# Attention and two mixtures of experts on one core: where the output's zeros, the noise, the last first-layer weights and the G copies are issued

**Profile.** The page is one execution under the profiler, slowest core; times in us unless marked ns, Lnnn a source line. Parts: engine busy times, 40 slices in busy tenths (PEclk is TensorE's granted clock), DMA queues, the critical chain, the costliest instruction groups (busy, mean ns, idle before and its releaser), DMA issues.

```text
span 650.0 us, 15639 instructions
## 1 busy us (share of the span) xinstructions
PE 552.1 (85%) x5340; PEld 341.5 (53%) x5341; DVE 346.0 (53%) x593; ACT 259.2 (40%) x559; POOL 241.2 (37%) x203
## 2 busy tenths in 40 slices
PE   4889999998787566641599999999999999999992
PEld 3789889997354243330254454545455445544440
DVE  5367787775621016847666655666555666321220
ACT  2577788873210002202134443434434344433440
POOL 2465545546000000012145454544455445544221
PEclk9789999997798777775599999999999999999996
DMA  5689999632999999995245564545464553333332
GB/s 142 209 223 249 267 270 261 169 93 64 332 340 400 395 400 408 404 367 129 44 99 117 84 147 84 133 76 124 84 143 81 123 101 52 52 50 39 45 48 32
DMA packets 92635, 111.81 MB, mean 172 GB/s; under 512 B 33216, under 2 KB 58720, under 8 KB 92592
## 3 DMA queue, kind: packets, MB, share of 16 engines
q1 hardware_dynamic: 80624, 87.27, 41.8%
q0 software_dynamic: 11584, 22.89, 21.3%
q10 hardware_dynamic: 384, 1.05, 0.8%
HBM read 87.27 MB, written 21.82 MB: 168 GB/s over the span
## 4 chain that ended last, share of the span: by engine, by line
PE 71%; DMA 14%; SPq 6%; DVE 4%; issue 2%; ACT 1%; POOL 0%; DVEq 0%; ACTq 0%; POOLq 0%
PE ps L931 44%; DMA arena<-in_moe_w_dram 13%; SPq L422 5%; PE ps L656 4%; PE ps L922 4%; PE ps L668 4%; PE ps L701 4%; PE ps L672 4%; PE ps L731 3%; PE ps L712 2%; PE ps L687 2%; PE ps L875 1%; DMA out_dram<-comb,arena 1%; DVE arena L1510 1%; DVE stat L1480 1%
## 5 line engine op out<-in xcount | busy, mean ns | idle before, releaser
L931 PE MATMUL ps<-arena 128*128 x1320 | 301.1, 382 | 4.0 <-issue 2.7
L931 PEld LDWEIGHTS ps<-arena 128*128 128x128 f16 x1320 | 126.1, 98 | 144.1 <-issue 12.2
L1545 DVE SCALAR_TENSOR_TENSOR arena<-ps,arena 128x1024 f16<-128x1024 f32 x55 | 67.3, 1224 | 143.6 <-ACT arena L1121 143.6
L1121 ACT ACTIVATE arena<-ps 128x512 f16<-128x512 f32 x110 | 59.7, 594 | 138.3 <-PE ps L922 138.3
L615 POOL DMA_INDIRECT out_dram<-arena x27 | 49.6, 1838 | 75.4 <-ACT arena L1133 40.7
L606 POOL DMA_INDIRECT arena<-slot_rows,zeros x55 | 56.6, 1029 | 54.7 <-DMA arena<-slot_rows,zeros 21.9
L615 POOL DMA_INDIRECT out_dram<-logits,arena x14 | 26.8, 1913 | 51.5 <-ACT logits L1133 34.2
L615 POOL DMA_INDIRECT out_dram<-comb,arena x14 | 24.0, 1717 | 36.8 <-DMA out_dram<-logits,arena 20.3
L1510 DVE SCALAR_TENSOR_TENSOR arena<-arena,stat 128x2048 f16<-128x2048 f32 x16 | 37.4, 2342 | 0.0
L1130 ACT ACTIVATE small<-arena,stat 128x1 f32 (+1 forms) x55 | 16.2, 294 | 51.9 <-PE ps L931 43.9
L922 PEld LDWEIGHTS ps<-small,arena 128*128 x440 | 29.5, 98 | 13.8 <-issue 1.0
(11 more groups left out here) (242 smaller groups left out, 765.4 us busy)
## 6 DMA issues: line engine op xcount, KB each, us to landing
arena<-in_moe_w_dram SPq DMA_DIRECT2D x20, 2048.0 KB, 21.0
arena<-in_moe_w_dram SPq DMA_DIRECT2D x12, 1024.0 KB, 6.9
arena<-in_moe_w_dram SPq DMA_DIRECT2D x24, 512.0 KB, 3.3
out_dram<-zeros POOLq DMA_DIRECT2D x2, 3200.0 KB, 17.8
arena<-in_q_dram SPq DMA_DIRECT2D x16, 384.0 KB, 4.7
arena<-in_k_dram SPq DMA_DIRECT2D x16, 384.0 KB, 5.4
arena<-in_v_dram SPq DMA_DIRECT2D x32, 176.0 KB
arena<-arena SPq DMA_DIRECT2D x8, 128.0 KB
```

Source lines behind the costliest of these rows:

```text
L931: last = mm(psY[par], hT[par][:, ph, c, :], W2[:, bass.ds(expert, 1), pw, c, :].rearrange("p o n -> p (o n)"), start=(c == 0 and ph == 0 a ...
L1121: nc.scalar.activation(hT[par][:, 0, 4 * n:4 * n + 4, :].rearrange("p c n -> p (c n)"), psH[par][:, n, :], ACT.Relu).then_inc(relu_act, 1)
L1545: V.scalar_tensor_tensor(out=hT[i % 2][:, 1].rearrange("p c n -> p (c n)"), in0=psH[i % 2].rearrange("p a n -> p (a n)"), scalar=0.0, in1= ...
```

**Old kernel.**

| | before |
|---|---|
| median of 3 runs | 652.79 us (649.62 to 653.08) |
| profiled execution: its own time, its span | 652.11 us, 650.0 us |
| mean granted TensorE clock | 0.919 |
| busy: TensorE, VectorE, ScalarE, GpSimd | 85%, 53%, 40%, 37% |
| bytes moved by DMA | 111.81 MB, mean 172 GB/s |
| chain of waits: TensorE, DMA, SyncE's queue, VectorE | 71%, 14%, 6%, 4% |

**Computes.**

```python
# attention: q, k, v (4, 8, 768, 64), windows of 16 + 32 + 8 keys and 8 memory keys
x = attention(q, k, v, mem_k, mem_v)            # -> (3072, 512)

# soft mixture: 8 experts, 4 slots each, w1 (8, 512, 1024), w2 (8, 1024, 512)
logits = x @ phi
d = softmax(logits, over tokens); slot_input = d.T @ x
slot_out[e] = relu(slot_input[e] @ w1[e]) @ w2[e]
x = softmax(logits, over slots) @ slot_out      # -> (3072, 512)

# sparse mixture: two experts of 8 for each token, weights w1b, w2b
noisy = x @ w_gate + log1p(exp(x @ w_noise)) * noise
top2, top2_w = best two of noisy, softmax over the two
out = zeros(3072, 512)
for e in range(8):
    h = relu(x[mask] @ w1b[e])
    out[mask] += top2_w * (h @ w2b[e])
```

**Modification.** Five things. The zeros of the output go out in four DMAs (quarters of each partition's rows) that GpSimd issues in attention's last batch and behind it, not in two after attention. The noise is loaded by SyncE in the last batch's second step, into a buffer of its own. All eight w1b are issued before the first W2; before, the eighth stood behind it. The sixteen copies of G16 to Gs are issued by three queues (six SyncE, five ScalarE, five GpSimd; before, eight and eight), GpSimd's behind its first two gathers. And TensorE's first tile starts `down` when the first half of W2's low part is there, and waits for the second half before the chunks that use it.

```diff
--- before.py
+++ after.py
@@ -74,6 +74,7 @@
         iota16 = sb("iota16", [P, P], F16)
         entry16 = sb("entry16", [P, NT * 2, 2], F16)
         pid = sb("pid", [P, 2])
+        noise_in = sb("noise_in", [P, NT * E])
         ps = ctx.enter_context(nc.psum_tensor("ps", [P, 8, 512], F32))
 
         def at(slot, start, size):
@@ -138,7 +139,7 @@
         dflat = at(11, 3072, NT * NS)
         lgT = at(11, 3072, NT * NS)
         nl, tmp, oh0 = [grid(lflat, i) for i in range(3)]
-        noise_sb = grid(at(11, SLOT - 256, RT), 0)
+        noise_sb = grid(noise_in, 0)
 
         noise_q, nl_q, tmp_q = [x.rearrange("p (j n t) e -> p n t j e", j=4, n=2) for x in (noise_sb, nl, tmp)]
         oh1, sel, pos, nl2 = [grid(dflat, i) for i in range(4)]
@@ -191,6 +192,13 @@
         G16 = at(9, E * FQ, E * FQ).bitcast(F16).rearrange("p (a e n) -> p a e n", a=2, e=E)
 
         Gs = at(10, 0, SLOT).bitcast(F16).rearrange("p (j e n) -> p j e n", j=4, e=E)
+
+        SPREAD = [[(0, 0), (0, 1), (0, 2), (0, 3), (2, 0), (2, 1)], [(1, 0), (1, 1), (1, 2), (1, 3), (3, 0)],
+                  [(2, 2), (2, 3), (3, 1), (3, 2), (3, 3)]]
+
+        def spread_g(r, j):
+            return (Gs[r * Q:(r + 1) * Q, j].rearrange("p e n -> p (e n)"),
+                    G16[j * Q:(j + 1) * Q, r % 2].rearrange("p e n -> p (e n)"))
@@ -249,6 +257,7 @@
         w2_loaded = [sem(f"w2_loaded{i}") for i in range(E)]
         w2_raw = sem("w2_raw")
         w2_ready = sem("w2_ready")
+        w2_half = sem("w2_half")
         w2_peak = sem("w2_peak")
         w2_high = sem("w2_high")
         x_turned = sem("x_turned")
@@ -268,6 +277,7 @@
         ghi_ready = sem("ghi_ready")
         glo_ready = sem("glo_ready")
         gs_loaded = sem("gs_loaded")
+        gs_spread = sem("gs_spread")
         kw_zeroed = sem("kw_zeroed")
         chain = sem("chain")
         comb_shifted = sem("comb_shifted")
@@ -402,6 +412,8 @@
                     load_memv(*((b, m + 1) if m + 1 < PPB else (b + 1, 0)))
                 if not last and (b, m) != (B - 2, PPB - 1):
                     load_early(b, m)
+                if last and m == 1:
+                    sp.dma_start(noise_sb, noise.rearrange("(t p) e -> p t e", p=P)).then_inc(noise_loaded, 16)
 
             load_qk(0, 0)
             load_memv(0, 0)
@@ -431,7 +443,6 @@
 
             sp.wait_ge(pv_done, PAIRS)
             sp.wait_ge(scores_done, PAIRS)
-            sp.dma_start(noise_sb, noise.rearrange("(t p) e -> p t e", p=P)).then_inc(noise_loaded, 16)
             load_a(6)
             load_a(7)
             sp.wait_ge(logits_moved, 1)
@@ -457,12 +468,11 @@
                              w2b[bass.ds(e, 1)].rearrange("o (c p) n -> p (o c) n", p=P)
                              ).then_inc(w2_loaded[k], 16)
 
-            for e in range(E - 1):
+            for e in range(E):
                 load_b(e)
             sp.wait_ge(perm_ready, 1)
             used_a(9)
             load_w2(0)
-            load_b(E - 1)
             sp.wait_ge(listed, 1)
             used_a(10)
             load_w2(1)
@@ -470,10 +480,8 @@
             sp.sem_inc(w2_raw, 1)
 
             sp.wait_ge(ghi_ready, E)
-            for r in (0, 2):
-                for j in range(4):
-                    sp.dma_start(Gs[r * Q:(r + 1) * Q, j].rearrange("p e n -> p (e n)"),
-                                 G16[j * Q:(j + 1) * Q, 0].rearrange("p e n -> p (e n)")).then_inc(gs_loaded, 16)
+            for r, j in SPREAD[0]:
+                sp.dma_start(*spread_g(r, j)).then_inc(gs_loaded, 16)
             sp.wait_ge(w2_loaded[1], 16)
             sp.sem_inc(w2_raw, 1)
 
@@ -482,7 +490,8 @@
                 dst = at(k + 1 if k < E - 1 else 9, 0, SLOT).rearrange("p (c n) -> p c n", c=FT)
                 src = w2b[bass.ds(e, 1)].rearrange("o (c p) n -> p (o c) n", p=P)
                 if k == E - 1:
-                    sp.wait_ge(gs_loaded, 16 * 16)
+                    sp.wait_ge(gs_loaded, 16 * 11)
+                    sp.wait_ge(gs_spread, 16 * 5)
                 for n in range(4):
                     sp.wait_ge(added, 16 * (6 * (k - 2) + n + 1))
                     own = slice(n * (FT // 4), (n + 1) * (FT // 4))
@@ -532,6 +541,13 @@
                                       mvn[i][64:64 + NM, :].unsqueeze(1).to_broadcast([NM, CH, D])
                                       ).then_inc(memv_spread, 1)
 
+            def zero_out(n):
+
+                flat = out.rearrange("(p i) (h n) -> p (i h) n", p=P, h=2)
+                own = slice(n * flat.shape[1] // 4, (n + 1) * flat.shape[1] // 4)
+                pool.dma_start(flat[:, own], zeros[:, :].unsqueeze(1).to_broadcast(
+                    [P, own.stop - own.start, 256])).then_inc(out_zeroed, 16)
+
             reorder(0, 0)
             reorder(0, 1)
             nc.gpsimd.memset(zeros[:, :], 0.0).then_inc(dz, 1)
@@ -561,15 +577,13 @@
                 for m in range(PPB):
                     reorder(b, m)
                     spread_memv(*((b, m - 2) if m >= 2 else (b - 1, m + PPB - 2)), b * PPB + m + 1)
+                    if b == B - 1 and m >= 1:
+                        zero_out(m - 1)
             spread_memv(B - 1, PPB - 2, PAIRS)
+            zero_out(3)
             spread_memv(B - 1, PPB - 1, PAIRS)
 
 
-            pool.wait_ge(scores_done, PAIRS)
-            rows = out.shape[0] // P
-            for h in range(2):
-                pool.dma_start(out.rearrange("(i p) n -> p i n", p=P)[:, :, h * 256:(h + 1) * 256],
-                               zeros[:, :].unsqueeze(1).to_broadcast([P, rows, 256])).then_inc(out_zeroed, 16)
             pool.wait_ge(const_ready, 2)
             pool.dma_start(slot_rows[2 * N:2 * N + P], trow[:, :]).then_inc(spare_stored, 16)
 
@@ -620,9 +634,15 @@
             pool.wait_ge(spare_stored, 16)
             pool.wait_ge(rows_stored, 16)
             pool.wait_ge(slot_row_ready, 1)
-            for i in range(AHEAD):
+            gather(0)
+            gather(1)
+            pool.wait_ge(ghi_ready, E)
+            pool.wait_ge(glo_ready, E)
+            for r, j in SPREAD[2]:
+                pool.dma_start(*spread_g(r, j)).then_inc(gs_spread, 16)
+            for i in range(2, AHEAD):
                 gather(i)
-            pool.wait_ge(out_zeroed, 32)
+            pool.wait_ge(out_zeroed, 64)
             for i in range(TILES):
                 add(i)
                 if i + AHEAD < TILES:
@@ -939,16 +959,21 @@
             def place_of(i):
                 return pe.value_load(te[0:1, bass.ds(i, 1)], min_val=0, max_val=E - 1)
 
-            def tile(i, par, last=False, early=False):
+            def tile(i, par, last=False, early=False, first=False):
                 expert = place_of(i)
                 if not last:
                     spread(i + 1, 1 - par)
                     following = expert_of(i + 1)
                 if not early:
                     pe.wait_ge(y2_scaled, i - 1)
-                pe.wait_ge(w2_ready, expert + 1)
+                if first:
+                    pe.wait_ge(w2_half, 1)
+                else:
+                    pe.wait_ge(w2_ready, expert + 1)
                 pe.wait_ge(relu_act, 2 * i + 1)
                 down(i, par, expert, ((0, 0), (0, 1)), range(4))
+                if first:
+                    pe.wait_ge(w2_ready, 1)
                 pe.wait_ge(relu_act, 2 * i + 2)
                 down(i, par, expert, ((0, 0), (0, 1)), range(4, FT))
                 if not last:
@@ -959,10 +984,11 @@
                 down(i, par, expert, ((1, 0),), range(FT)).then_inc(y2_done, 1)
 
             pe.wait_ge(te_ready, 1)
-            pe.wait_ge(gs_loaded, 16 * 16)
+            pe.wait_ge(gs_loaded, 16 * 11)
+            pe.wait_ge(gs_spread, 16 * 5)
             spread(0, 0)
             hidden(0, 0, expert_of(0))
-            tile(0, 0, early=True)
+            tile(0, 0, early=True, first=True)
             tile(1, 1, early=True)
             with pe.Fori(1, (TILES - 1) // 2) as i:
                 tile(i * 2, 0)
@@ -1137,10 +1163,8 @@
                 last = nc.scalar.activation(G16[:, 0, e, :], G[:, e, :], ACT.Copy, scale=sclG[:, e:e + 1])
                 last.then_inc(ghi_ready, 1)
             act.wait_ge(glo_ready, E)
-            for r in (1, 3):
-                for j in range(4):
-                    act.dma_start(Gs[r * Q:(r + 1) * Q, j].rearrange("p e n -> p (e n)"),
-                                  G16[j * Q:(j + 1) * Q, 1].rearrange("p e n -> p (e n)")).then_inc(gs_loaded, 16)
+            for r, j in SPREAD[1]:
+                act.dma_start(*spread_g(r, j)).then_inc(gs_loaded, 16)
 
             act.wait_ge(te_ready, 1)
             place(0, 0, early=True)
@@ -1414,7 +1438,7 @@
             for kk, oh in enumerate((oh0, oh1)):
                 link(V.tensor_tensor(tmp, pos, oh, ALU.mult))
                 link(V.tensor_reduce(posf.rearrange("p (t k) -> p t k", k=2)[:, :, kk], tmp, AX, ALU.add))
-            dve.wait_ge(out_zeroed, 32)
+            dve.wait_ge(out_zeroed, 64)
```

(2 more changed lines are left out.)

**Effect.** Faster: a run takes 2.7% less time than it did.

The changed kernel takes 634.02 us (median of 4 runs, 631.94 to 637.26) beside 652.5 us for the kernel before on the same chip: ratio 0.973, 95% interval 0.968 to 0.978, so 18.5 us faster. The profiled execution took 634.77 us, with a span of 632.7 us.

The account below looks back on a forecast made before the run. DMA engines were taken to bound the stretch from attention's end to the last first-layer weights, then a chain of small steps. 20 + 5 + 2 - 1 = 26 us off 652.8, leaning towards less gain: 628 us, range 621 to 637.

Parts of the forecast that it names:

- The zeros' delay of the weights: Behind attention: two DMAs of 6.55 MB delay the weights by 16.5 us plus about 4 us of lower rate; 20 us go.
- GpSimd's issues and contention with attention's last loads: In attention's last steps, where the zeros now go and the engines are mostly free: 1 us of loss.
- the strongest way to a slower kernel: Zeros delay attention's last loads and GpSimd's reordering, weights come no earlier: 657 us; slower by over 0.5% had chance 0.02.
- The last w1b ahead of the first W2 starts the last first layer earlier, until VectorE's routing is the limit: Last first layer starts one 2 MB load (5.3 us) earlier, then VectorE's maxima of G limit: 5 us gained.
- G's copies on three queues and the start on half of W2: Before the first tile: the second W2 split is no longer waited for, if Gs comes as much earlier; 2 us gained.
- The tiles themselves don't change: From the first tile on: the tiles were expected to stay the same, with no term in the sum.

**Why the prediction came out as it did.**

The forecast was 628 us (621 to 637); the kernel took 634.0, so the direction, the main cause and the range held, and 18.5 us were gained where the sum had 26. The main cause: 6.55 MB of zeros no longer stand in front of the weights. With them alone put back behind attention the kernel took 641.5 us, 0.987 of the kernel before where the changed kernel takes 0.973, so some 9 us of the gain hang on their place. With two of their four quarters issued a step later than in the changed kernel, so that none goes out with attention's last q and k loads, it took 628.1 us, on the same chip 13.4 us less than with all four behind attention.

- *The zeros' delay of the weights, 20 us: 16.5 us for their bytes and 4 us for a lower rate while they run.* Too large by 4 us: from the first weight load to the last expert the stage shrank by 15.9 us. The prediction read the lower rate as a price of zeros in flight beside weights. In the kernel before, hardly any weights moved then: from 168 to 180 us the zeros moved 3.97 MB and SyncE's queue 0.04 MB, since the noise's 3072 pieces of 32 bytes stood in it ahead of the weights. With the zeros behind attention and the noise early, 2.63 MB of zeros and 2.30 MB of weights moved in the same stretch, at 412 GB/s and not 336, and the stage was 3.6 us shorter than before. So the 4 us belong to the noise's place, as far as traces tell; with the noise alone put back behind attention the stage took 55.6 us, no more than the 57.0 us as changed, but there no zeros were beside it. The zeros alone then cost 12.3 to 13.5 us and not 16.5. That fits a room that the weights can't fill: in the changed kernel SyncE waits up to 9.0 us for a slot before it can issue the next load, and the loads move 347 GB/s from 168 to 192 us, where the sum had 397. No run shows this cause alone.
- *GpSimd's issues and contention with attention's last loads, 1 us.* This is the term that was furthest off. They cost 7.8 us in the profiled execution (attention's last three steps in 31.8 us instead of 24.0), 4.9 us of it visible in when the first weight load behind attention goes out. The prediction read a DMA share of 0.05 in attention's last 10 us and argued from the mean; but most of the zeros go out earlier, where the q, k and v loads stand in bursts (in the kernel before a share of 0.67 from 132 to 136 us, 0.09 from 140 to 144), and one DMA of 1.6 MB beside them is enough to make one of them late: a k load landed in 10.4 us instead of 4.1, and in another execution of the same kernel ScalarE waited 7.5 us for a v load. TensorE then paid twice, 3.9 us of waiting and 4.2 us for work at the lower clock. With the second and third quarter of the zeros a step later the three steps took 25.5 us, and the kernel 628.1 us, all four runs within 3.3 us. The prediction named the mechanism only as the strongest way to a slower kernel, and with too little weight for a loss in between.
- The Trainium skill says, in "DMA: Bandwidth & Descriptors", Queues, rings and completion order, that each DMA engine takes turns between the queue rows that have work for it, a packet at a time. The traces agree: beside the late k load, from 135 to 138 us, GpSimd's queue and SyncE's moved 258 packets each, the zeros 4 KB a packet, the loads 0.5 KB.
- *The last w1b ahead of the first W2 starts the last first layer earlier, until VectorE's routing is the limit: 5 us.* Right in mechanism and nearly in size: 5.1 us between the last expert and G's last maximum, and the eight maxima follow each other without a gap. With the old order alone VectorE stood 4.0 us for the eighth G, of which 0.8 came back later, and the stretch to the last maximum was 3.5 to 4.0 us longer; what the other 1 us or so was isn't shown.
- *G's copies on three queues and the start on half of W2: 2 us.* 1.2 us. The second half of the split (2.3 of 4.6 us) is no longer waited for, but the copies didn't come as much earlier, which was the condition: the first tile is now released by relu behind the copies. With two queues in place of three the way from G's last maximum to the first tile was 21.6 us instead of 20.4 to 20.8.
- The Trainium skill, in "DMA: Bandwidth & Descriptors", Issuing engines are not separate DMA queues, says that issuing from several engines saves only the sequencers' issue time. The trace agrees: about 1 us from a third queue for sixteen copies.
- *"The tiles themselves don't change"*: right, 332.7 us before and after.

What stays open: why the late load is the k load in some executions and the v load or hardly any in others (in the trace with the v load late the zeros were issued 0.3 us ahead of the k load, which took 4.2 us), and whether the noise's small pieces add to it. The kernel with the noise alone back behind attention took 635.4 us, but its one traced execution (630.7 us) was the fastest of its four and lost only 1.3 us in attention.

**What to carry to other kernels.**

Moving a bulk write out of a DMA-bound stage paid 12 to 13 us here where its bytes at the stage's rate are 16.5: ask whether the loads behind it can use the room, and look for that in the waits for buffers, not in the mean rate. Where it goes, don't look at the mean busy share but at the loads with the least time to spare: a bulk DMA issued beside such a load can double its landing time, and a TensorE that runs dry then pays again at the lower clock. And before a low rate is put down to the bulk DMA, count what each queue moved: here a small DMA of 32-byte pieces held up the weights behind it in its own queue.

**What the runs showed of the hardware.**

- With zeros and the noise's 32-byte pieces in flight the DMA engines moved 336 GB/s from 168 to 180 us (share 1.03), and the weights behind the noise in SyncE's queue did not come: 1,200 packets with 0.04 MB beside the zeros' 1,002 with 3.97 MB. The noise, 96 KB, took 20.8 us to land there, and 4.8 us in the kernel with the zeros behind attention, where it went out early. With zeros and weights in flight they moved 412 GB/s (share 1.02), in 662 and 660 packets.
- Zeros alone moved 314 GB/s with neighbouring rows on neighbouring partitions and 315 GB/s with a block of whole rows for each partition (161 to 165 us in both kernels).
- A DMA of 1.6 MB from GpSimd's queue, issued 0.1 us behind a 384 KB load of SyncE's queue: the load took 10.4 us; the same load took 4.1 us in the kernel before. In four other executions with that pair within 0.3 us of each other the load took 4.2 to 10.3 us, and in the one with 4.2 ScalarE waited 7.5 us for a v load behind it.
- After 3.9 us without work TensorE's granted clock was 0.56 in the stretch from 140 to 150 us, where the kernel before has 1.00; the 48 matmuls that start at 146.44 us took 2.79 us instead of 1.52, as they do at 1.2 GHz in place of 2.4.
